# Attention scores by pairs of heads: 64-row products on both halves of the array, and one shared fifth tile

### What is the reference?

```
q, k, v: 4 x 8 x 576 x 64 (32 heads, 576 rows, 64 wide);  s: 4 x 8 x 576
scores = q @ k.T / 8 + min(-(cum[q] - cum[k]), 0),  cum = cumsum(max(s, 0)),  causal
attn   = exp(scores - max) / (sum + 1e-9);   x = attn @ v          -> 2304 x 512
top-2 of 8 experts by (x @ w_gate + log1p(exp(x @ w_noise)) * noise)
x = sum over both experts of weight * (relu(x @ w1[e]) @ w2[e])    512 -> 1024 -> 512
out = (sigmoid(x @ w_gate2) * (x @ w_val)) @ w_out                 512 -> 1536 -> 512
```

### What was edited?

Attention is done pair by pair. The parts of both heads of a pair lie in one tile: QH and QL hold the high and low queries, KH and KL the high and low keys, head 0 in rows 0 to 63, head 1 in rows 64 to 127. Tiles 0 to 3 are made by 64-row products (QH KH, QL KH, QH KL) and a two-row product with the running sums, each once per head, head 0 into one bank of PB and head 1 into the other. The fifth tiles of both heads (64 rows each) are one tile of 128 rows: POOL lays the last 64 query columns of each head into a block-diagonal QTH and QTL. The pair has 9 score tiles where it had 10, and 10 groups of transposes and copies, three of them on ACT and seven on DVE, where there were six and four. The evictions `high` and `low` take all 128 partitions. POOL makes both the high and the low part of the first expert's early weights. The order of the work on each engine is written anew, and the reciprocals of the sums go through memory in 9 rows a pair and three loads.

```diff
-EVAC_ACT = (0, 1, 2)
-EVAC_DVE = (3, 4)
+ACT_COPIES = (4, 5, 8)
+DVE_COPIES = (0, 1, 2, 3, 6, 7, 9)
...
         def _(pool):
...
-                        nc.gpsimd.tensor_copy(Q2[i][0:64, 0:S], Q1[i][0:64, 0:S].bitcast(F32)).then_inc(q2_done, 1)
...
-                        nc.gpsimd.tensor_copy(K1[i][64:P, :], K1[i][0:64, :].bitcast(F32)).then_inc(k1_done, 1)
...
+                for done, src, dst in ((qh_done, QH, QTH), (ql_done, QL, QTL)):
+                    pool.wait_ge(done, p + 1)
+                    for x in range(2):
+                        half = slice(64 * x, 64 * x + 64)
+                        nc.gpsimd.tensor_copy(dst[pp][half, half], src[pp][half, P * TAIL:S].bitcast(F32)
+                                              ).then_inc(tails_done, 1)
...
+            def split_early(n):
...
+                nc.gpsimd.tensor_copy(WX[:, 0, 0, cols], raw[0][:, cols]).then_inc(w_high, 1)
                 pool.wait_ge(w_high, n + 1)
...
+                nc.gpsimd.tensor_tensor(WX[:, 0, 1, cols], raw[0][:, cols], WX[:, 0, 0, cols].bitcast(F32), ALU.subtract
+                                        ).then_inc(w_early, 1)
...
         def _(act):
...
+            def query_high(p, pp):
+                if bounded(p):
+                    act.wait_ge(q_turned, p + 1)
+                    nc.scalar.activation(QH[pp][:, :], PA[:, 0:S], ACT.Copy, scale=SCALE).then_inc(qh_done, 1)
...
+                r_added()
+                exp(0)
+                exp(1)
+                query_high(p + 1, 1 - pp)
+                copy(8, p - 1, 1 - pp)
+                exp(2)
+                exp(3)
+                r_copy()
+                key_high(p + 1, 1 - pp)
+                exp(4)
+                exp(5)
+                exp(6)
+                exp(7)
+                copy(4)
+                copy(5)
+                exp(8)
...
         def _(dve):
...
+                least(0)
+                least(1)
+                copy(6, p - 1, 1 - pp)
+                copy(7, p - 1, 1 - pp)
+                query_low(p + 1, 1 - pp)
+                out_scaled(p - 2)
+                least(2)
+                least(3)
+                reciprocals()
+                copy(9, p - 1, 1 - pp)
+                least(4)
+                least(5)
+                key_low(p + 1, 1 - pp)
+                copy(0)
+                copy(1)
+                least(6)
+                least(7)
+                copy(2)
+                copy(3)
+                least(8)
...
         def _(pe):
...
-                pe.matmul(PB[:, bank:bank + w], Q1[i][:, P * j:P * j + P], K1[i][:, k0:k0 + w],
-                          start=True, stop=False)
-                last = pe.matmul(PB[:, bank:bank + w], Q2[i][0:66, P * j:P * j + P], K2[i][0:66, k0:k0 + w],
-                                 start=False, stop=True)
...
+                    at_least(pe, masked, TILES * p + 2 * j)
+                    if j < TAIL:
+                        w = max(KEYS[j], 256)
+                        for n, (q_, k_) in enumerate(((QH, KH), (QL, KH), (QH, KL))):
+                            for x in range(2):
+                                half = slice(64 * x, 64 * x + 64)
+                                pe.matmul(PB[:, 512 * x:512 * x + w], q_[pp][half, P * j:P * j + P], k_[pp][half, 0:w],
+                                          start=(n == 0), stop=False)
+                        for x in range(2):
+                            last = pe.matmul(PB[:, 512 * x:512 * x + w], unit[64 * x:64 * x + 2, :],
+                                             cum[pp][64 * x:64 * x + 2, 0:w], start=False, stop=True)
+                    else:
+                        pe.wait_ge(tails_done, 4 * p + 4)
+                        for z in range(2):
+                            keys = slice(HALF * z, HALF * (z + 1))
+                            acc = PB[:, 512 * z:512 * z + HALF]
+                            for n, (q_, k_) in enumerate(((QTH, KH), (QTL, KH), (QTH, KL))):
+                                pe.matmul(acc, q_[pp][:, :], k_[pp][:, keys], start=(n == 0), stop=False)
+                            last = pe.matmul(acc, units[0:66, :], cum[pp][0:66, keys], start=False, stop=True)
+                    last.then_inc(scored, 1)
...
+                score(0)
+                turn_probs(6, p - 1, 1 - pp)
+                turn_probs(7, p - 1, 1 - pp)
+                turn_query(p + 1, 1 - pp)
+                score(1)
+                turn_probs(8, p - 1, 1 - pp)
+                turn_probs(9, p - 1, 1 - pp)
+                weigh(0)
+                weigh(1)
+                score(2)
...
+                turn_r()
+                turn_key(p + 1, 1 - pp)
+                turn_probs(0)
+                turn_probs(1)
+                weigh(2)
+                score(3)
+                turn_probs(2)
+                turn_probs(3)
+                weigh(3)
+                score(4)
+                turn_probs(4)
+                turn_probs(5)
+                weigh(4)
```

More of the change, by code:

```diff
@@ L47 @@
 EARLY = 512
[L48 removed]
+EARLY_FROM = 4
 PARTS = 2
[L53 removed]
+BUSY = (8, 16, 5, 4)
 WOB = 4
@@ L59 @@
 KPAD = P * QT
-TURNED_AT = [sum((j + 1) * ROWS[j] for j in range(n)) for n in range(QT + 1)]
+TURNED_AT = [sum((j + 1) * P for j in range(n)) for n in range(QT)]
+TILES, TURNS = 2 * QT - 1, 2 * QT
+TAIL, SPLIT = QT - 1, 3
 HALF = S // 2
@@ L462, in program @@
         outs = (PD[:, 0:512], PD[:, 512:1024], PC[:, 512:1024])
[L464 to L500, removed]
+        def copied(p, idx):
+            if idx in ACT_COPIES:
+                return copied_act, len(ACT_COPIES) * p + ACT_COPIES.index(idx) + 1
+            return copied_dve, len(DVE_COPIES) * p + DVE_COPIES.index(idx) + 1
@@ new lines, in sum_col, with turned_in, bounded, attention @@
+        def sum_col(i):
+            return TAIL if i == TILES - 1 else i // 2 + QT * (i % 2)
+        def turned_in(p):
+            return PC if isinstance(p, int) and p == 0 else PA
+        def bounded(p, lowest=0, highest=PAIRS - 1):
+            return not isinstance(p, int) or lowest <= p <= highest
+        def attention(engine, one_pair, behind=None):
+            for p in range(2):
+                one_pair(p, p)
+            if behind is not None:
+                behind()
+            with engine.Fori(1, PAIRS // 2 - 1) as g_:
+                for pp in range(2):
+                    one_pair(2 * g_ + pp, pp)
+            for p in range(PAIRS - 2, PAIRS + 1):
+                one_pair(p, p % 2)
@@ L580, in store_r @@
                 sp.sem_inc(sp_passed, 1)
-                heads = slice(2 * pr, 2 * pr + 2) if isinstance(pr, int) else bass.ds(2 * pr, 2)
-                sp.dma_start(r_d[heads, :].rearrange("h (j p) -> (h j) p", p=P), r_rows[0:2 * QT, :]
-                             ).then_inc(r_stored, 16)
+                row = r_d[pr:pr + 1, :] if isinstance(pr, int) else r_d[bass.ds(pr, 1), :]
+                sp.dma_start(row.rearrange("a (i p) -> (a i) p", p=P), r_rows[0:TILES, :]).then_inc(r_stored, 16)
             def load_r(pr):
@@ L590, in load_r, with loads @@
                 sp.sem_inc(sp_passed, 1)
[L591 to L607, removed]
+                row = r_d[pr:pr + 1, :] if isinstance(pr, int) else r_d[bass.ds(pr, 1), :]
+                sp.dma_start(RT[0:D, :], row[:, 0:S].to_broadcast([D, S])).then_inc(r_loaded, 16)
+                sp.dma_start(RT[D:P, P * TAIL:S], row[:, S:QT * P].to_broadcast([D, S - P * TAIL])).then_inc(r_loaded, 16)
+                sp.dma_start(RT[D:P, 0:P * TAIL], row[:, QT * P:TILES * P].to_broadcast([D, P * TAIL])
+                             ).then_inc(r_loaded, 16)
+            load_qk(3, 1)
+            load_v(1, 1)
+            def loads(p, pp):
+                store_r(p - 1)
+                load_qk(p + 3, 1 - pp)
+                load_r(p - 1)
+                load_v(p + 1, 1 - pp)
+            loads(1, 1)
+            with sp.Fori(1, PAIRS // 2 - 2) as g_:
                 for pp in range(2):
-                    loads(g_, pp)
-            store_r(PAIRS - 5)
-            load_qk(PAIRS - 1, 1)
+                    loads(2 * g_ + pp, pp)
+            loads(PAIRS - 4, 0)
+            store_r(PAIRS - 4)
             sp.wait_ge(zeroed, 2)
@@ L688, in _ @@
         def _(pool):
+            for tile in cum:
+                last = nc.gpsimd.memset(tile[0:66, :].bitcast(F32), 0.0)
+            last.then_inc(cum_zeroed, 1)
             nc.gpsimd.memset(ident[:, :], 0.0)
@@ L696, in _ @@
                                     pattern=[[-1, 5 * P]], channel_multiplier=1).then_inc(const_ready, 1)
[L698 to L703, removed]
+            nc.gpsimd.memset(unit[:, :].bitcast(F32), 1.0)
+            for tile in (units, *QTH, *QTL):
+                nc.gpsimd.memset(tile[:, :].bitcast(F32), 0.0)
@@ L704, in _ @@
+            nc.gpsimd.memset(prob_tail[:, S:KPAD], 0.0)
             for tile in vin:
-                nc.gpsimd.memset(tile[:, QT - 1, :, :], 0.0)
```

(185 more changed lines are left out.)

495 lines of the change are left out of this document (152 added, 343 removed).

### What did one profiled run look like?

The page is one execution under the profiler, slowest core; times in us unless marked ns, Lnnn a source line. Parts: engine busy times, 40 slices in busy tenths (PEclk is TensorE's granted clock), DMA queues, the critical chain, the costliest instruction groups (busy, mean ns, idle before and its releaser), DMA issues.

```text
span 1259.1 us, 23708 instructions
## 1 busy us (share of the span) xinstructions
PE 1229.8 (98%) x7318; PEld 1068.4 (85%) x7319; DVE 563.9 (45%) x1140; ACT 492.1 (39%) x1068; POOL 371.1 (29%) x415
## 2 busy tenths in 40 slices
PE   8999999989999999999999999899999999999998
PEld 7777777778888888888888888799999999999997
DVE  7688888544060506051414080554361634526211
ACT  6688888533333334343333333312122121121211
POOL 4224443224453535354545363310100101000000
PEclk9899999999999999999999999999999999999999
DMA  5733332453243653334142411310100101000000
GB/s 103 205 92 97 85 95 53 164 191 86 70 146 100 235 183 115 110 107 149 68 139 78 150 33 42 117 51 18 43 17 26 50 26 50 0 25 0 26 1 26
DMA packets 102954, 106.07 MB, mean 84 GB/s; under 512 B 70666, under 2 KB 70816, under 8 KB 102876
## 3 DMA queue, kind: packets, MB, share of 16 engines
q1 hardware_dynamic: 85372, 68.56, 18.3%
q0 software_dynamic: 7280, 20.86, 5.9%
q10 hardware_dynamic: 10256, 16.06, 3.7%
HBM read 84.47 MB, written 22.81 MB: 85 GB/s over the span
## 4 chain that ended last, share of the span: by engine, by line
PE 85%; DVE 7%; issue 4%; ACT 2%; DMA 1%; DVEq 1%; ACTq 0%; POOL 0%; POOLq 0%
PE PB L1743 10%; PE PB L1742 10%; PE PB L1741 10%; PE PD L1741 9%; PE PD L1743 9%; PE PD L1742 9%; PE PA L1743 4%; PE PA L1741 4%; PE PA L1742 4%; PE PC L1776 3%; PE PC L1572 2%; DVE probT L1161 2%; PE PA L1749 1%; DVE Q L1151 1%; PE PC L1742 1%
## 5 line engine op out<-in xcount | busy, mean ns | idle before, releaser
L1389 DVE CAST WX<-raw 128x1024 fp32r<-128x1024 f32 x56 | 57.0, 1018 | 274.8 <-DMA raw<-in_moe_w 274.8
L833 POOL TENSOR_TENSOR hsTl<-hsT,hsTh 128x512 fp32r<-128x512 f32 x84 | 124.1, 1499 | 109.6 <-ACT hsT L1059 109.5
L1741 PE MATMUL PB<-WX,xsTh 128*128 x344 | 137.5, 400 | 2.0 <-POOL xsTl L824 1.5
L1444 DVE TENSOR_TENSOR gv<-sig,PB 128x384 f32<-128x384 f32 x72 | 39.9, 554 | 216.7 <-PE PB L1743 161.6
L1741 PE MATMUL PD<-WX,hsTh 128*128 x336 | 135.2, 402 | 0.0
L1743 PE MATMUL PB<-WX,xsTl 128*128 x344 | 134.8, 392 | 0.0
L1742 PE MATMUL PB<-WX,xsTh 128*128 x344 | 134.6, 391 | 0.0
L1743 PE MATMUL PD<-WX,hsTl 128*128 x336 | 131.6, 392 | 0.0
L1742 PE MATMUL PD<-WX,hsTh 128*128 x336 | 130.9, 390 | 0.0
L904 ACT ACTIVATE prob<-scores,nmax 128x128 f32<-128x128 f32 (+4 forms) x160 | 95.7, 598 | 24.6 <-DVE nmax L1182 19.1
L824 POOL TENSOR_TENSOR xsTl<-xsT,xsTh 128x512 fp32r<-128x512 f32 x42 | 61.3, 1459 | 134.5 <-ACT xsT L1042 134.5
(11 more groups left out here) (269 smaller groups left out, 2709.3 us busy)
## 6 DMA issues: line engine op xcount, KB each, us to landing
raw<-in_moe_w SPq DMA_DIRECT2D x28, 1024.0 KB, 5.1
y_d<-ys ACTq DMA_DIRECT2D x43, 256.0 KB, 3.1
out<-fin SPq DMA_DIRECT2D x18, 256.0 KB, 2.2
RT<-r_d SPq DMA_DIRECT2D x30, 144.0 KB, 2.9
qin<-in_q SPq DMA_DIRECT2D x32, 128.0 KB, 2.3
vin<-in_v SPq DMA_DIRECT2D x32, 128.0 KB, 2.4
raw<-in_moe_w ACTq DMA_DIRECT2D x4, 1024.0 KB, 11.8
x_d<-xtok SPq DMA_DIRECT2D x8, 512.0 KB, 3.3
```

What stands on the lines that cost most here:

```text
L833: nc.gpsimd.tensor_tensor(hsTl[:, cols], hsT[:, cols], hsTh[:, cols].bitcast(F32), ALU.subtract).then_inc(hTl_done, 1)
L1389: nc.vector.tensor_copy(high, source).then_inc(w_high, 1)
L1444: nc.vector.tensor_tensor(gv[:, :], sig[:, :], PB[:, 512 * (f % 2):512 * (f % 2) + GN], ALU.mult).then_inc(gv_done, 1)
L1741: pe.matmul(acc, hi, w_hi, start=first, stop=False)
```

### How long did it take before?

| | |
|---|---|
| time, median of 3 | 1258.1 us (1258.03 to 1259.24) |
| the profiled execution's own time | 1260.77 us |
| its span | 1259.1 us |
| busy PE / DVE / ACT / POOL | 1229.8 / 563.9 / 492.1 / 371.1 us |
| mean granted TensorE clock | 0.995 |
| share of the chain that ended last: PE / DVE / ACT | 85% / 7% / 2% |

### Faster or slower?

Change in run time: +2.0%.

| | before | after |
|---|---|---|
| time, median of 4 | 1258.67 us (1258.03 to 1259.53) | 1283.3 us (1278.93 to 1290.63) |
| ratio, 95% interval | | 1.0202 (1.0183 to 1.0221) |
| span of the profiled execution | 1259.1 us | 1288.9 us |
| busy PE / DVE / ACT | 1229.8 / 563.9 / 492.1 us | 1249.5 / 531.1 / 450.4 us |

What follows compares the result with a forecast made beforehand. The prediction took a step to last PE's work plus short waits for late helpers. From 1258.67 us, 0.8 us less per pair, 13 us over 16 pairs, and about 1 us back for the drain gave 1246 us, between 1235 and 1264.

Steps and rivals of the forecast that it cites:

- PE keeps four passes per pair, 13.2 us become 12.4: Attention's middle, tiles 0 to 3: 64-row products run side by side, so PE's passes stay four and a pair takes 0.8 us less.
- The rival, that the halves do not overlap: Attention's score tiles: four more passes per pair, 2.6 us, some 1 us absorbed by shorter waits; near 1284 us, slower given 0.19.
- ACT and DVE fall to about 9 us per pair: Attention's evictions and copies: fewer of them take both engines from some 11.5 us per pair to about 9.
- Shorter waits bring the rest, 0.5 us per pair: PE's waits for helpers in attention: shortening them gives what the five saved transposes, about 0.3 us, leave of 0.8 per pair.
- The longer drain: End of attention: one more serial chain for the last sums costs about 1 us.

### Why was the prediction wrong?

**The main cause.** PE loses time when the form of its products changes, that is, how many rows of the array they use (128 or 66, 64, 2), and the new score tiles change it three times each: into 64 rows, from 64 to 2 rows, from 2 to 128 rows. The last two cost 0.09 and 0.19 us more than a step between equal forms, 0.28 us for each of four tiles, 1.1 us per pair. The first costs 0.17 us more once a pair, behind the transposes of the queries, and nothing more behind the weighted sums. These 1.3 us are a little more than the whole growth of the step, from 13.27 to 14.40 us. All else that changed in a step, a new wait on one side, fewer transposes and shorter waits on the other, makes about -0.2 us, by subtraction. Giving the product with the running sums 64 rows instead of 2, and nothing else, took 0.56 us off each pair and 7.3 us off the kernel (1283.3 to 1276.0). Given the form of before (one 128-row and one 66-row product per head), the kernel took 7.5 us less (1283.3 to 1275.8), and 10.1 us less (1274.0 to 1263.9) where the order of the work had been freed of most waits. By the Trainium skill (TensorEngine Tiling (Array Packing), Key Properties), "Changing tiling mode (not just tile) drains the TensorE". The trace agrees in that the starts behind three of these changes come 0.09 to 0.19 us late and the weights for them are not loaded ahead; that the array stands empty, it does not show.

The form alone is not the 24.6 us. Freeing the order alone gave back 9.3 us (1283.3 to 1274.0), form and order together 19.4 (to 1263.9). The 5 us that are left do not come from the steps of a pair, which are shorter there than before (12.84 against 13.27 us): at the thirteenth of the 16 pairs this kernel is 4.3 us ahead, the longer end of attention takes that away, and 3.2 us are lost behind it, of which 2.2 us are one idle of PE with no releaser and the rest stays open.

**PE keeps four passes per pair, 13.2 us become 12.4.** Half right. The 64-row products of two heads do run side by side: their starts lie 3 ns apart in the median, and the passes follow at 0.12 us for 256 columns. The Trainium skill (TensorE: Matmul & The Clock Gate, Measured speedup vs the span model) has about 4 ns between the starts of products on different tiles of the array, measured on 32-row tiles, which the trace bears out for 64 rows. The step that failed is that PE's time was taken from columns and products alone. The changes of form between them were put at nothing, and they cost 1.3 us per pair. In its scores the kernel before has no such loss: its 66-row and 128-row products follow each other at the plain step, 0.13 us for 288 columns. Next to them it has one that could have been read before the change. Once a pair its transposes go from 128 rows to the 64 rows of a fifth tile, and that step is 0.20 us where the one between equal transposes is 0.11.

**The rival, that the halves do not overlap, at 1284 us.** The number is near the measured one (1283.3 us) by luck, and its reason is false. The halves overlap. Whoever had taken the total for proof would have been misled; the starts of the single products tell the two apart.

**ACT and DVE fall to about 9 us per pair.** Right: 23.81 and 25.70 us of 40 us are 8.6 and 9.3 us in a step of 14.4. Their busy time was not what bound the pair.

**Shorter waits bring the rest, 0.5 us per pair.** Wrong: a new wait came, longer than this. The scores of both heads use both banks of PB, the outputs have one buffer, and DVE did the low queries and the scaling ahead of the evictions that PE needed. So PE stood still for 0.9 us per pair ahead of the weighted sums. An order that moves the evictions ahead, and the weighted sums behind the next score tile, brought the kernel from a ratio of 1.0202 to 1.0115 and the pair from 14.40 to 13.83 us. The form and the order both matter, and one hides the other: with the form of before alone, 0.5 of the 1.3 us that the form gave went into waits.

**The longer drain, that is, the end of attention when the last pairs run out, costs 1 us.** Too small. With heads as steps the last pairs thin out one head at a time, and the gates of the first batch run ahead of the last weighted sums. PE's timeline of the kernel before:

```profile
230.84 1.18 PE L1679 MATMUL PA<-xT,Wg 128*32 128x512 f32 x16
231.95 2.99 PE L1649 MATMUL PD<-probT,vin 128*64 128x128 f32 x60
...
240.31 1.04 PE L1704 MATMUL PB<-ident,xT 128*128 128x128 f32 x8
```

and of the kernel after, where a wait for a copy and the last sums' own transposes stand in front, and the first gates come behind:

```profile
253.22 1.01 PE L1507 MATMUL PC<-ident,prob_tail 128*128 128x128 f32 x5 [1.00 <-DVE probT L1120]
254.07 0.82 PE L1590 MATMUL PA<-ident,r_wide 128*128 128x128 f32 x5
254.82 2.40 PE L1540 MATMUL PD<-probT,vin 128*64 128x128 f32 x40
...
257.74 1.18 PE L1607 MATMUL PA<-xT,Wg 128*32 128x512 f32 x16
...
265.19 1.04 PE L1632 MATMUL PB<-ident,xT 128*128 128x128 f32 x8
```

From the thirteenth of the 16 pairs' outputs to the first product on expert rows the time grew from 52.9 to 60.1 us. Two steps longer by 1.1 us are the cause named above, so by estimate some 5 us are the longer end. In the kernel with the better order and the form of before, whose steps are shorter than before, the same stretch is 57.3 us, 4.4 longer than before; at a mean granted clock of 0.97 there, 1.7 of these are the clock, by estimate. So it loses at the end what it had gained in the middle. No run took the end apart, so how these 3 to 5 us split between the wait for the copy, the spreading of the last sums and the later gates stays open. The start of attention is some 3 us longer too, read off the outputs' times and the granted clock only; its cause stays open. The two kernels with the scores in the form of before (one 128-row and one 66-row product) mix both heads in a score, so that the experts' share of tokens may differ. The experts' stage hardly shows it: from the first product on expert rows to the first of the feed-forward layer it is 537.6 and 538.0 us there, 537.2 before and 537.3 after.

### What carries over to other kernels?

A product on half the rows is free beside its twin, but going into and out of that form is not: count the changes of form along PE's order, at 0.1 to 0.2 us each as measured here, next to the columns, and keep the passes of one tile in one form, even by padding a 2-row product with zeros to 64 (here 7.3 of the 24.6 us; no run put this padding and the better order together). When a change takes work off two engines that were nearly full, look next for what the third will wait for, which is an order (a buffer that one engine frees late) and no busy time. A pipeline with steps twice as long has an end that is longer too.

### What did the runs show of the hardware?

- 64-row products on the two halves of the array, into two PSUM banks: starts 3 ns apart in the median and at most 9 ns in 143 of 147 pairs (60 to 240 us), steps of 0.12, 0.17 and 0.24 us per pair of products for 256, 384 and 512 columns of the 4-byte rounded type, the same as one 128-row product.
- The step behind a product grows by 0.09 us from 64 to 2 rows and from 64 to 128 rows, by 0.19 us from 2 to 128 rows, and by 0.09 us from 128-row to 64-row transposes in the kernel before (0.203 against 0.109 us). Within a form the next weights are loaded from the start of the product before; across these changes the load starts with its product. Between 128 and 66 rows it does not grow: 0.12 us for 256 columns either way.
- Evictions of 128 partitions by 576 took 758 ns on DVE and 650 ns on ACT, those of 64 partitions, in the kernel before, 756 and 646 ns.
- The granted clock was 0.993 to 0.997 in the four timed executions of the kernel after, at 1290.63 and 1278.93 us for those two ends. Of the spread of 12 us, (0.997 - 0.993) x 1283 = 5 us go with it by estimate, and 3.4 us are the one idle of PE in the profiled execution.
